# The last result tile in two column halves, and small turns of the identity in the opening of TensorE's program

**Trace summary.** The page is one execution under the profiler, slowest core; times in us unless marked ns, Lnnn a source line. Parts: engine busy times, 40 slices in busy tenths (PEclk is TensorE's granted clock), DMA queues, the critical chain, the costliest instruction groups (busy, mean ns, idle before and its releaser), DMA issues.

```text
span 360.8 us, 7309 instructions
## 1 busy us (share of the span) xinstructions
PE 351.7 (97%) x2847; PEld 320.7 (89%) x2848; DVE 215.5 (60%) x572; ACT 177.5 (49%) x450; POOL 88.8 (25%) x165
## 2 busy tenths in 40 slices
PE   8889999999999999999999999999999999999995
PEld 3558989998889999999889999998999999998883
DVE  6896898778785797889693942116843444440000
ACT  4887667776676688562564612114652111112221
POOL 4899795445553000000120300003400000000000
PEclk9999999999999999999999999999999999999998
DMA  7962343433314033312000000010350000002222
GB/s 223 392 234 67 99 117 112 125 99 111 112 48 161 2 116 119 116 38 80 0 2 1 0 2 0 2 44 1 119 172 3 2 0 2 0 0 92 87 87 94
DMA packets 12089, 27.77 MB, mean 77 GB/s; under 512 B 1552, under 2 KB 3984, under 8 KB 12048
## 3 DMA queue, kind: packets, MB, share of 16 engines
q1 hardware_dynamic: 11760, 27.10, 22.5%
q10 hardware_dynamic: 288, 0.13, 0.2%
HBM read 24.08 MB, written 3.15 MB: 75 GB/s over the span
## 4 chain that ended last, share of the span: by engine, by line
PE 92%; DVE 4%; DMA 1%; issue 1%; POOL 1%; ACT 0%; DVEq 0%
PE bank L1572 20%; PE bank L1574 20%; PE bank L1573 20%; PE bank L1533 19%; PE bank L1512 5%; PE bank L1488 5%; PE bank L1440 3%; DVE p_sb L1062 2%; DMA counts<-in_n_keys 1%; DVE denom L1071 0%; DVE xT L1084 0%; POOL p_sb L626 0%; ACT p_sb L726 0%; DVE pt_sb L1079 0%; DVE table L1041 0%
## 5 line engine op out<-in xcount | busy, mean ns | idle before, releaser
L1533 PE MATMUL bank<-xT,w_hi 128*128 128x384 f32 x256 | 69.5, 344 | 0.0
L626 POOL TENSOR_SCALAR p_sb<-p_sb,denom 128x256 f32<-128x256 f32 (+1 forms) x96 | 46.8, 502 | 38.4 <-DVE denom L1073 38.4
L726 ACT ACTIVATE p_sb<-p_sb,row_min 128x256 f32<-128x256 f32 (+1 forms) x96 | 46.3, 486 | 17.6 <-DVE row_min L1062 17.4
L1533 PEld LDWEIGHTS bank<-xT,w_hi 128*128 128x128 f32 x256 | 45.8, 188 | 0.3 <-issue 0.2
L1533 PE MATMUL bank<-xT,w_lo 128*128 128x384 f32 x128 | 44.1, 344 | 0.0
L1099 DVE SCALAR_TENSOR_TENSOR c_sb<-h_sb,conv_sb,c_sb 128x382 f32<-128x382 f32 (+1 forms) x64 | 42.6, 666 | 2.3
L1572 PE MATMUL bank<-g_hi,w_hi 128*128 128x386 f32 (+1 forms) x128 | 43.3, 338 | 0.0
L1574 PE MATMUL bank<-g_hi,w_lo 128*128 128x386 f32 (+1 forms) x128 | 43.2, 337 | 0.0
L1573 PE MATMUL bank<-g_lo,w_hi 128*128 128x386 f32 (+1 forms) x128 | 43.1, 337 | 0.0
L1062 DVE CUSTOM_DVE_ANT_0 p_sb<-bank,table 128x256 f32<-128x256 f32 (+1 forms) x96 | 33.0, 398 | 8.2 <-PE bank L1440 8.1
L647 POOL TENSOR_SCALAR rstd<-mean_var 128x1 f32<-128x1 f32 x12 | 4.7, 389 | 129.2 <-DVE mean_var L1127 129.2
(11 more groups left out here) (94 smaller groups left out, 779.4 us busy)
## 6 DMA issues: line engine op xcount, KB each, us to landing
stage<-in_weights SPq DMA_DIRECT2D x17, 512.0 KB, 3.3
v_sb<-in_v SPq DMA_DIRECT2D x8, 390.0 KB, 3.9
k_sb<-in_k SPq DMA_DIRECT2D x8, 384.0 KB, 4.2
out_dram<-out_sb SPq DMA_DIRECT2D x12, 256.0 KB, 2.1
q_sb<-in_q SPq DMA_DIRECT2D x13, 192.0 KB, 2.6
v_sb<-in_v SPq DMA_DIRECT2D x6, 260.0 KB, 4.0
k_sb<-in_k SPq DMA_DIRECT2D x5, 256.0 KB, 3.8
stage_late<-in_weights SPq DMA_DIRECT2D x2, 512.0 KB, 11.3
```

What stands on the lines that cost most here:

```text
L626: nc.gpsimd.tensor_scalar(probs_h, probs_h, denom[:, u % SLOTS, h:h + 1], 1.0, ALU.mult, ALU.mult).then_inc(scaled, 1)
L726: nc.scalar.activation(p_sb[:, u % SLOTS, h, 0:n], p_sb[:, u % SLOTS, h, 0:n], ACT.Exp, bias=row_min[:, u % SLOTS, h:h + 1], scale=-1.0, a ...
L1533: last = nc.tensor.matmul(h_bank(j)[:, 0:C], w, x, start=r == 0, stop=r == F1_GROUP - 1)
```

**Starting point.**

- median of 3 runs: 362.45 us (362.4 to 362.66)
- the profiled execution: 362.56 us
- its span in the profile: 360.8 us
- TensorE busy: 351.7 us, 97%
- VectorE busy: 215.5 us, 60%
- ScalarE busy: 177.5 us, 49%
- GpSimd busy: 88.8 us, 25%
- share of TensorE in the chain that ended last: 92%

**Reference program.**

```python
# 1 attention: 8 global keys and a local window of 96, with a distance bias
scores = scale * np.matmul(q, k.transpose(0, 1, 3, 2)) + bias
scores = np.where(keep, scores, -1000000000.0)
a = np.exp(scores - max); a = a / (sum(a) + 1e-09)
x = matmul(a, v)                        # (2, 768, 512)
# 2 gated layer: 512 -> 1024 -> 512, three taps along the sequence
h = np.maximum(x @ w_in, 0.0)
gate = 1.0 / (1.0 + np.exp(-conv_out))  # conv_out: taps of h
x = h * gate @ w_out
# 3 spatial gating
h = np.maximum(x @ w_in, 0.0)           # u, v: its halves of 512
v_s = np.einsum('ts,bsd->btd', w_spatial, v_n) + b_spatial[None, :, None]
return (u * v_s) @ w_out                # (2, 768, 512)
```

**Change tried.** The last of the 12 result tiles is made as two groups of 256 columns in two PSUM banks. Each has its own copy and its own store of 128 KB; the waits for stores count one more. At the start, 32 turns of the identity (a 32-row quarter at a time, 128 columns of weights, 32 moving columns, in turn into four banks) stand where one product of zeros with 512 columns stood. The wait for the identity stands before them.

```diff
-WARM = (1, 3, 3, 3)
+WARM = (8, 3, 3, 3)
...
+RESULTS = (16 * (B * NT // 2), 16 * (B * NT // 2 + 1))
...
+        def result_parts(i):
+            if i < B * NT - 1:
+                return [(slice(0, DM), i % 4)]
+            return [(slice(0, DM // 2), i % 4), (slice(DM // 2, DM), (i + 1) % 4)]
...
-                sp.wait_ge(left_o, i + 1)
-                sp.dma_start(out[b, j * P:(j + 1) * P, :], out_sb[:, i % 2, :]).then_inc(stored[i % 2], 16)
-            for s in stored:
-                sp.wait_ge(s, 16 * (B * NT // 2))
+                for n, (cols, _) in enumerate(result_parts(i)):
+                    sp.wait_ge(left_o, i + n + 1)
+                    sp.dma_start(out[b, j * P:(j + 1) * P, cols], out_sb[:, i % 2, cols]).then_inc(stored[i % 2], 16)
+            sp.wait_ge(stored[0], RESULTS[0])
+            sp.wait_ge(stored[1], RESULTS[1])
...
             def copy_out(i):
-                act.wait_ge(o_done, i + 1)
                 if i >= 2:
                     act.wait_ge(stored[i % 2], 16 * (i // 2))
-                nc.scalar.copy(out_sb[:, i % 2, :], banks[i % 4][:]).then_inc(left_o, 1)
+                for n, (cols, bank) in enumerate(result_parts(i)):
+                    act.wait_ge(o_done, i + n + 1)
+                    nc.scalar.copy(out_sb[:, i % 2, cols], banks[bank][:, cols]).then_inc(left_o, 1)
...
             for i in SCORE_BANKS:
                 nc.tensor.matmul(banks[i][:], zeros[:, 0:P], zeros[:], start=True, stop=True)
-            warm(WARM[0])
+            pe.wait_ge(consts, 8)
+            for n in range(WARM[0]):
+                for i, bank in enumerate((3, 4, 6, 7)):
+                    rows = slice(i * PART, (i + 1) * PART)
+                    nc.tensor.transpose(banks[bank][:, n * PART:(n + 1) * PART], ident[rows, :], ident[rows, rows])
             scores(0)
             warm(WARM[1])
             scores(1)
             warm(WARM[2])
-            pe.wait_ge(consts, 8)
...
-                group(banks[i % 4][:],
-                      [(gt[b][:, 0, d, rows], gt[b][:, 1, d, rows], w3_hi[:, SP0 + d * DM:SP0 + (d + 1) * DM],
-                        w3_lo[:, SP0 + d * DM:SP0 + (d + 1) * DM]) for d in range(KH)], o_done)
+                for n, (cols, bank) in enumerate(result_parts(i)):
+                    if n > 0:
+                        pe.wait_ge(left_o, i + n - 3)
+                    at = [slice(SP0 + d * DM + cols.start, SP0 + d * DM + cols.stop) for d in range(KH)]
+                    group(banks[bank][:, cols],
+                          [(gt[b][:, 0, d, rows], gt[b][:, 1, d, rows], w3_hi[:, at[d]], w3_lo[:, at[d]])
+                           for d in range(KH)], o_done)
```

More of the change, by code:

```diff
@@ L491, in unless_banded @@
             with eng.If(flag < 1):
-                for s in stored:
-                    eng.wait_ge(s, 16 * (B * NT // 2))
+                eng.wait_ge(stored[0], RESULTS[0])
+                eng.wait_ge(stored[1], RESULTS[1])
                 general()
```

**After the run.** The edit hardly moved the run time (-0.32%).

The changed kernel takes 361.28 us (median of 10 runs, 361.15 to 361.62), against 362.56 us before (10 runs, 361.84 to 363.15). The ratio is 0.9968, 95% interval 0.9959 to 0.9978: 1.3 us less. The span of the profiled execution went from 360.8 to 359.5 us, and that execution took 361.26 us.

What follows compares the result with a forecast made beforehand. The prediction took TensorE, busy without a gap from about 30 us, to set the time. It summed 362.45 - 0.5 (tail) + 0.15 (start) to about 362.1 us, range 361.4 to 363.1.

Steps and rivals of the forecast that it cites:

- The tail's size: After the last products: halving the last tile's copy and store was to save 0.5 us.
- the shorter copy: Last tile: a last copy of 256 columns takes 0.35 us instead of 0.58, 0.23 us less.
- the smaller store on the wire: Last store: 128 KB instead of 256 KB, about 0.35 us less at near 360 GB/s, of which 0.25 counted.
- TensorE's time in the tail: Last row tile: 24 products at 0.12 us replace 12 at 0.24, weight loads hidden, no change in TensorE's time.
- The start: Before the first scores: 32 turns replace one 0.63 us product of zeros, likeliest cost 0 to 0.2 us.
- The slack: At the start: VectorE takes the first score at 6.42 us, its table being late; over a microsecond of delay is free.
- the 0.15 us put into the sum: At the start: the loss from the turns as entered in the sum, from a likeliest 0 to 0.2 us.
- The price of a load: Start turns: some 100 ns per 128-column load; 32 take 3.2 us serially, under 1 us with row quarters side by side.
- The other side: At the start: serial 100 ns loads make VectorE's chain 0.9 us late; with tail gain of only 0.2, 363.2 us.

Runs made afterwards that it cites:

- the tail alone: The kernel after with the start of before, so only the last tile in halves is changed against the kernel before: 361.36 us, ratio 0.997.
- The start alone: The kernel before with only the 32 turns added in place of one product of zeros, its last tile whole: 362.62 us, ratio 1.0.

**Why the prediction was wrong.**

The prediction was 362.1 us, with 361.4 to 363.1 as its range and only 0.32 for a gain over 0.2%. The time is 361.28 us, below the range.

**Main cause.** The gain is that a 16 KB instruction fetch of TensorE no longer meets the last store. Before, the fetch began at 357.79 us, just behind the store's first packet, and the last of 16 completion writes came at 359.84 us, 1.24 us after the fifteenth; the store landed 3.4 us after its issue. After, the fetches are at 355.94 and 359.42 us, and the last store lands in 2.2 us. With one wait added to TensorE's program before the branch at its end, and the last tile, its copy and its store left whole, the kernel before fell from 362.66 to 361.53 us and that store landed in 2.1 us. In three kernels with a whole last tile and no such wait (the kernel before, the same with the new start, the same with 85 more instructions), the fetch was at 357.6 to 358.1 us and the sixteenth write 1.24 to 1.68 us behind the fifteenth. The records name no DMA engine for a packet; that the fetch and the late packets are on the same one is inferred. Of the sixteen writes one alone is late, and in all three kernels the eight packets of the late part start when the fetch ends, to within 0.02 us; the same holds for the first half's store after the change. Why that part waited even where the fetch began 0.49 us behind the store's first packet (with the new start alone) stays open.

**Why it moved.** The fetches follow TensorE's branch behind its last product, and TensorE comes to that branch while products still wait in its queue. Before, it began to load the branch's flag at 351.95 us, 3.93 us ahead of the start of its last product; after, at 354.07 us, 2.01 us ahead. At 0.23 us and 0.12 us for a product these are both about 17 products, so short products at the end bring the branch nearer to the end. That a fixed number of instructions fits ahead in the queue is inferred from these two figures. The first fetch starts 1.0 to 1.2 us after the branch does in all eight traces, and the second, which is the one that met the last store, 0.7 to 1.4 us after the branch is over. Holding TensorE back moves them: with the wait for the last copy but one, which ended at 354.22 us, the flag's load began at 354.25 and the first fetch at 356.33 us; in the kernel after, with a wait for the last group, the load began at 356.41 and the first fetch at 358.33 us. The Trainium skill, "Runtime: NRT & Kernel Launch", section "Instruction fetch mechanics", says that instructions come in blocks of 16 KB by the sequencer's own DMA queue and that a taken branch out of the window forces a fetch before execution goes on. The trace agrees as far as it goes: the packets of that queue are of 16 KB, and TensorE's branch record is 3.4 to 3.8 us long where those of GpSimd, VectorE and ScalarE are 0.05 to 0.07 us. The Trainium skill, "DMA: Bandwidth & Descriptors", section "Why a DMA increments its semaphore by 16 and not by 1", says that a transfer's engines finish independently and that only the full count means that all landed; the trace agrees, with 15 writes by 358.60 and one at 359.84 us.

**The tail's size.** This is the step that failed. The prediction counted 0.23 us for the shorter copy and 0.25 us for the smaller store on the wire, minus 0.5 in all, where the tail alone gave 1.17 us (361.36 against 362.53 us). It took the store's time to be that of its bytes, put the late end of the store and TensorE's fetches at nothing, and didn't ask why 3.9 us lay between the last copy's end (356.89) and the end of the span (360.8), when the median store landed in 2.1 us. The transfer rates that it read showed small rates of 9 to 36 GB/s after the busy slices: that was the late part, with one 8 KB instruction packet of another queue among it. What it counted gave less: the last store was issued 0.12 us earlier (copy 0.21 us shorter, started 0.10 us later), and its last packet was done no earlier than the fifteen punctual parts of the whole store (358.65 against 358.60 us). The second store's issue took 0.83 us instead of 0.33 in this trace, and 0.71 with the tail alone, but 0.33 in two other kernels with halves (172 instructions added; a wait for the last group added before the branch); the reason wasn't found. In all four kernels the store's first packet starts 0.5 us after the issue ends, so the longer issue used up most of what the fewer bytes gave. In the one with that wait, where the first half's store was complete at 356.76 us, the last store landed in 1.9 us, so some of the bytes' gain is there when nothing stands in its way. Little of it could show in the time: after the change ScalarE comes to the common end at 359.0 us and SyncE, behind the last store, at 359.2. The halves by themselves aren't resolved: 361.36 us with halves, 361.53 with the whole tile and the wait, each against its own runs of before, with ratios (0.997 and 0.9972) whose intervals overlap.

**TensorE's time in the tail.** Right: 24 products of 256 columns took the time of 12 of 512, one every 0.12 us with their weight loads hidden, and the last copy began within 0.10 us of before.

**The start.** The prediction gave 0 to 0.2 us of loss and priced 32 loads at up to 3.2 us. The 32 turns took 1.05 us in all, the scores started at 4.95 instead of 4.60 us, and VectorE still took the first one at 6.42 us, since it waits for its table. The start alone measured 362.62 us, ratio 1.0 (0.9991 to 1.0009). The slack was read rightly; the 0.15 us put into the sum was 0. The price of a load was not: it came from 48 loads of 32 columns in 1.19 us, scaled by columns, but after the change the same 48 loads took 0.67 us, so the 25 ns were not what such a load must take.

**The other side.** The way to a slower kernel, serial loads that delay the first score, didn't occur: the loads came 29 ns apart (0.93 us for 32), not 100.

**What to carry to other kernels.**

Compare the landing of the last store with that of the stores before it. If it is longer and one completion comes alone, look for an instruction fetch in the same stretch, and for the branch that it follows. Then move the end of the busiest engine's program by a wait already due before trimming copies and bytes. Try such a wait in both directions, since a branch that comes too late makes its engine the last one at the common end (here about 1.9 us more). A small change of a kernel's last instructions can gain or lose a microsecond in this way, and one part of it added back alone shows whether the gain is the one intended.

**What the runs showed of the hardware.**

- One 16 KB instruction packet beside the last 256 KB store put off one of its 16 completions by 1.24 to 1.68 us, in three kernels. The packet itself took 0.96 to 1.6 us there, and the held-up packets started when it ended, to within 0.02 us. Adding 85 instructions to the kernel before, or 172 to the kernel after, didn't bring the last fetches out of their place, though with 85 the fetch ahead of them was at 346.42 instead of 327.90 us; the time of the branch did.
- In these eight traces the branch behind TensorE's last product takes 3.4 to 3.8 us and is followed by two such fetches 3.2 to 3.9 us apart, the first 1.0 to 1.2 us after the branch starts.
- TensorE began to load the branch's flag some 17 products ahead of its last one, both with products of 0.23 us (3.93 us ahead) and of 0.12 us (2.01 us ahead).
- 32 loads of 128 columns on 32 rows, in turn in the four row quarters, took 0.93 us, 29 ns each. Loads of 32 columns on 64 rows took 25 ns each before and 14 ns after.
- 170 waits already met, 85 instructions in the trace, cost TensorE's stream about 0.2 us: the last copy started at 356.51 instead of 356.31 us, and the kernel took 0.3 us more.
